# Two vector sums moved to GpSimd, with three reorderings around them, in a chunked complex-decay attention

## The diff under test

Two additions go from DVE to POOL: `half_sums` (128 x 192) for units 1 to 15 and `sums` (128 x 576) for units 2 to 15. POOL waits for `phase_set`, which DVE's `phase` now raises, before the first, and for update 2 of the stage before the second. With this, `squares` and `sums` of a unit are made one stage later than before, in the stage that also takes its roots.

On DVE the first score block is taken out ahead of the second query update; `decay` stands between the two steps of the half angle, and `double 1` between the next two; update 1 no longer stands behind `level_scores 1`; the steps of the magnitude are spread between `double 5` and `update 5`. On ACT `repeat_decay` and `decay_wide` stand ahead of `angle`, and the four query copies ahead of the first block of level 6. On PE `scores(t, 2)` stands ahead of `increments(t - 1)`.

```diff
@@ scalar
-            squares(2)
...
                     act.preload_act_table_set("trig_and_small")
-                    angle(t + 1)
                     repeat_decay(t + 1)
...
                     decay_wide(t - 1)
+                if live(t + 1):
+                    angle(t + 1)
...
-                if live(t + 3):
-                    squares(t + 3)
+                if live(t + 2):
+                    squares(t + 2)
...
                         blocks_out(t, BY_MASK, g)
-                    blocks_out(t, LEVELS, 0)
                 if live(t + 1):
                     for f in range(4):
                         rows_out("q", QT[(t + 1) % 2], t + 1, f)
                 if live(t):
-                    blocks_out(t, LEVELS, 1)
+                    for g in both:
+                        blocks_out(t, LEVELS, g)
@@ gpsimd
+            def half_sums(u):
+                S = by_chunk(sg)
+                pool.wait_ge(s["phase_set"], u)
+                pool.wait_ge(s["turned"], fill_no["phase", u - 1, 1] + 1)
+                pool.tensor_tensor(pt, S[:, :, 0:4:2], S[:, :, 1:4:2], ALU.add).then_inc(s["phase_in"], 1)
+            def sums(u):
+                pool.wait_ge(s["squared"], u + 1)
+                pool.wait_ge(s["den_done"], u)
+                pool.tensor_tensor(m2, sx, sy, ALU.add).then_inc(s["summed"], 1)
+            for t in STAGES[2:]:
+                if live(t + 1):
+                    half_sums(t + 1)
+                if live(t + 2):
+                    pool.wait_ge(s["updated"], update_no(t, 4))
+                    sums(t + 2)
@@ vector
                     first_queries(t, 0)
+                    first_scores(t, 0)
                     first_queries(t, 1)
-                    first_scores(t, 0)
                     first_scores(t, 1)
...
                     residue(t + 1)
-                    half_angle(t + 1)
                     decay(t + 1)
-                if t == 0:
-                    sums(2)
+                    scaled_half(t + 1)
                 if L:
                     double(t, 1)
-                    level_scores(t, 1)
+                if A2:
+                    times_im(t + 1)
+                if L:
                     update(t, 1)
                 if A2:
                     phase(t + 1)
-                    half_sums(t + 1)
+                if L:
+                    level_scores(t, 1)
...
                 if A1:
-                    magnitude(t + 2)
+                    less_squared(t + 2)
                 if L:
                     double(t, 5)
+                if A1:
+                    over_root()
+                if L:
                     update(t, 5)
-                if live(t + 3):
-                    sums(t + 3)
+                if A1:
+                    whole_magnitude(t + 2)
@@ tensor
+                elif L:
+                    pe.wait_ge(s["updated"], update_no(t, 2))
+                    scores(t, 2)
                 if Y:
                     increments(t - 1)
-                if L and t < LAST:
-                    pe.wait_ge(s["updated"], update_no(t, 2))
-                    scores(t, 2)
```

More of the change, by code:

```diff
@@ L179, in attention @@
             squared rooted z_done h_done angle n_done cs_done turn_out r_twice r_wide y_out act_step
-            summed den_done r_done half_done phase_in phi_done rotated updated evacuated states dve_step
+            summed phase_set den_done r_done half_done phase_in phi_done rotated updated evacuated states dve_step
             scored last_out turned inc_done y_filled tri_set zeros_set zeros_out
@@ L575, in magnitude, with less_squared, over_root, whole_magnitude @@
                 tt(of_head(den, h), m, of_head(ax[u % 2], h), ALU.add).then_inc(first_of("den_done", h), 1)
+            def less_squared(u):
+                dve.wait_ge(s["rooted"], u + 1)
+                parts_done.append(step(tt(c0, m2, s2, ALU.subtract)))
+            def over_root():
+                settle(parts_done[-1])
+                parts_done.append(step(tt(c0, c0, w0, ALU.mult)))
+            def whole_magnitude(u):
+                settle(parts_done[-1])
+                step(stt(out=mag, in0=c0, scalar=0.5, in1=s0, op0=ALU.mult, op1=ALU.add))
+                settle()
+                tt(den, mag, ax[u % 2], ALU.add).then_inc(s["den_done"], 1)
             def residue(u, h=None):
@@ L586, in half_angle, with scaled_half, times_im @@
                 tt(of_head(tn, h), z, of_head(raw["im"][u % 2][:, :], h), ALU.mult).then_inc(first_of("half_done", h), 1)
+            def scaled_half(u):
+                settle(residue_done[-1])
+                half_scaled.append(step(stt(out=z1, in0=z1, scalar=-2.0, in1=z0, op0=ALU.add, op1=ALU.mult)))
+            def times_im(u):
+                settle(half_scaled[-1])
+                tt(tn, z1, raw["im"][u % 2][:, :], ALU.mult).then_inc(s["half_done"], 1)
             def decay(u):
@@ L595, in phase @@
                 dve.wait_ge(first_of("angle", h), u + 1)
-                turned_done.append(step(tt(of_head(sg, h), of_head(side, h), of_head(al, h), ALU.mult)))
+                if u:
+                    tt(sg, side, al, ALU.mult).then_inc(s["phase_set"], 1)
+                else:
+                    turned_done.append(step(tt(of_head(sg, h), of_head(side, h), of_head(al, h), ALU.mult)))
             def half_sums(u, h=None):
@@ L636, in first_keys @@
                 tt(pairs(K, 1, 0), pairs(K, 1, 0), pairs(R, 1, 1), ALU.mult).then_inc(s["updated"], 1)
-            e_done, residue_done, turned_done = {}, [], []
+            e_done, residue_done, turned_done, half_scaled, parts_done = {}, [], [], [], []
             def double(u, l):
```

## What the kernel has to compute

```
mag = np.sqrt(a_re * a_re + a_im * a_im)
scale = np.minimum(mag, 0.999) / (mag + 1e-06)
a_re_n, a_im_n = (a_re * scale, a_im * scale)
for t in range(S):
    ar, ai = (a_re_n[:, :, t, :, None], a_im_n[:, :, t, :, None])
    new_re = ar * S_re - ai * S_im
    new_im = ar * S_im + ai * S_re
    kv = np.einsum('bhd,bhe->bhde', k[:, :, t], v[:, :, t])
    S_re, S_im = (new_re + kv, new_im)
    y[:, :, t] = np.einsum('bhd,bhde->bhe', q[:, :, t], S_re)
```

## Baseline

| | us |
|---|---|
| median of 3 runs | 1306.3 |
| lowest, highest | 1304.51, 1306.67 |
| the profiled execution | 1304.98 |
| span of its profile | 1303.2 |

### One profiled run, no edit

One profiled execution on the slowest core, in us unless ns is written; L12 is line 12 of the kernel. 1 busy time (PEld: TensorE's weight loads), 2 busy tenths in 40 slices (PEclk: granted clock), 3 DMA queues, 4 the chain that ended last, 5 costly groups with the idle time before them and its releaser, 6 DMA issues.

```text
span 1303.2 us, 28918 instructions
## 1 busy us (share of the span) xinstructions
PE 1239.5 (95%) x12184; PEld 1082.7 (83%) x12184; DVE 709.6 (54%) x1037; ACT 661.0 (51%) x1236; POOL 177.4 (14%) x163
## 2 busy tenths in 40 slices
PE   6899999999999999999999999999999999999997
PEld 5788888888888888888888888888887899999996
DVE  6999999999999987512112111121123533344442
ACT  8888888888888856122221212212222444444443
POOL 1000000000000000111231412314134111111111
PEclk9999999999999998999999999999999999999999
DMA  7125666655565435300020100000003333344443
GB/s 139 38 56 154 168 185 185 186 157 153 165 167 156 130 104 201 133 25 1 7 44 1 42 8 7 19 1 25 1 7 91 90 113 121 139 140 137 137 143 118
DMA packets 198690, 126.85 MB, mean 97 GB/s; under 512 B 159388, under 2 KB 178627, under 8 KB 198576
## 3 DMA queue, kind: packets, MB, share of 16 engines
q1 hardware_dynamic: 192656, 115.43, 30.3%
q0 software_dynamic: 4352, 9.47, 2.0%
q10 hardware_dynamic: 1568, 0.30, 0.1%
HBM read 73.04 MB, written 53.70 MB: 97 GB/s over the span
## 4 chain that ended last, share of the span: by engine, by line
PE 59%; DMA 0%; issue 0%; POOL 0%; ACT 0%; DVE 0%; POOLq 0%; ACTq 0%
PE m_a L1558 12%; PE m_x L1572 12%; PE m_b L1558 11%; PE e_y L1705 10%; PE e_h L1696 10%; PE m_tr L1593 1%; PE e_tr L1666 1%; PE m_tr L1586 1%; PE m_tr L1579 1%; PE m_x L1671 0%; PE m_a L1603 0%; DMA xs_scratch<-x2s,pos 0%; DMA xe<-xs_scratch 0%; POOL xs_scratch L1351 0%; PE e_tr L1680 0%
## 5 line engine op out<-in xcount | busy, mean ns | idle before, releaser
L1464 DVE TENSOR_TENSOR pr<-asb,m_b 128x512 f32<-128x512 f32 x72 | 49.6, 688 | 333.4 <-ACT asb L1274 333.4
L1274 ACT COPY asb<-m_a 128x512 f32<-128x512 f32 x72 | 42.3, 588 | 345.1 <-PE m_b L1558 345.1
L901 PE MATMUL score<-QK 96*64 96x32 f32 x5376 | 183.7, 225 | 12.3 <-DVE QK L636 4.8
L901 PEld LDWEIGHTS score<-QK 96*64 96x64 f32 x5376 | 171.6, 139 | 27.2 <-DVE QK L636 8.0
L1363 POOL TENSOR_TENSOR pl<-pr,ph 128x512 fp32r<-128x512 f32 x71 | 91.4, 1288 | 332.5 <-ACT ph L1280 332.5
L666 DVE TENSOR_TENSOR QK<-QK,E 96x1536 f32<-96x1536 f32 x75 | 131.6, 1755 | 2.4 <-PE score L901 2.4
L1527 DVE SCALAR_TENSOR_TENSOR hl<-e_h,hh 128x512 fp32r<-128x512 f32 x64 | 44.3, 692 | 147.7 <-ACT hh L1317 147.7
L1696 PE MATMUL e_h<-xeh,early 128*128 128x512 f32 x384 | 119.8, 390 | 0.2 <-DVE xel L1518 0.2
L861 PE MATMUL turn<-msk,arena 128*96 128x128 f32 x576 | 85.4, 283 | 25.0 <-ACT QK L389 12.6
L861 PEld LDWEIGHTS turn<-msk,arena 128*96 128x96 f32 x576 | 56.2, 126 | 43.4 <-ACT QK L389 19.3
L1572 PE MATMUL m_x<-ph,WH 128*128 128x512 f32 x216 | 88.3, 409 | 0.6 <-POOL pl L1363 0.6
(11 more groups left out here) (245 smaller groups left out, 2844.4 us busy)
## 6 DMA issues: line engine op xcount, KB each, us to landing
xs_scratch<-zeros SPq DMA_DIRECT2D x12, 3072.0 KB, 11.3
raw<-w SPq DMA_DIRECT2D x19, 1536.0 KB, 6.9
xe<-xs_scratch SPq DMA_DIRECT2D x8, 768.0 KB
arena<-a_re SPq DMA_DIRECT2D x32, 144.0 KB, 2.7
arena<-k SPq DMA_DIRECT2D x32, 144.0 KB, 2.8
arena<-q SPq DMA_DIRECT2D x32, 144.0 KB, 3.0
vB<-v SPq DMA_DIRECT2D x64, 72.0 KB, 2.7
x_scratch<-y_sb SPq DMA_DIRECT2D x32, 144.0 KB, 2.9
```

The lines of the kernel that those rows point to most:

```text
L901: last = pe.matmul(score[n % 2][CH * g:CH * g + CH, a * HALF:(a + 1) * HALF], KT[i][0:R2, h, c * CH:(c + 1) * CH], x, start=True, stop=True)
L1274: act.copy(asb[:, n % 2, :], ap_[n % 2][:, 0:TW]).then_inc(s["a_out"], 1)
L1464: dve.tensor_tensor(pr[:, n % 2, :], asb[:, n % 2, :], bp_[n % 2][:, 0:TW], ALU.mult).then_inc(s["prod_done"], 1)
```

## Measured

The edit saved 0.92% of the run time.

| | before | changed |
|---|---|---|
| median of 4 runs, us | 1305.57 | 1294.15 |
| lowest, highest | 1304.51, 1306.67 | 1292.62, 1296.12 |
| the profiled execution | 1304.98 | 1294.17 |
| span of its profile | 1303.2 | 1292.3 |

The ratio is 0.9908, with a 95% interval of 0.9895 to 0.992: 11.4 us less, where 13.6 were worked out and 1292.0 was forecast.

What follows compares the result with a forecast made beforehand. DVE was taken to bound the attention stage, a PE and ACT chain some 0.2 us behind. 23.8 + 5.1 = 28.9, plus 0.1 for POOL, made 29.0 a stage; 13.6 us less in total, forecast 1292.0, range 1288 to 1301.

Steps and rivals of the forecast that it cites:

- What bounds the kernel: Attention stage: DVE has hardly a gap, a PE and ACT chain runs close beside; removing the sum alone brings 0.1 us.
- DVE up to update 4: DVE in a stage: block 0.10, half angle 0.22, half sums 0.39 saved, together 0.71; `reduced` at 16.1, update 4 ends 23.4.
- PE and ACT: Chain up to `scores(t, 6)`: PE's 0.57 us wait for the repeated decay goes; start moves from 24.54 to 23.8.
- Behind `scores(t, 6)`: From that product to the next `first_keys`: 5.1 us instead of 5.36; DVE fits inside with 0.2 to spare.
- POOL: POOL's additions, 1.45 and 0.5 us, holding DVE: bounds 0 and 1.68 a stage, 0.1 taken, for `double 3`.
- The sum: Total over stages: 12 times 0.9, plus 0.8, 0.7 and 1.3 for stages 13, 14 and 0, giving 13.6 us.
- Follow-up stalls eat half: Rival, chance 0.17: ACT late or POOL late; 0.3 to 0.7 a stage lost, 4 to 9 us, 1296 to 1301.
- POOL holds DVE: Rival, chance 0.07: predicated copy and scan held, 1.68 a stage; stage 30.3, 0.4 more than 29.9, total 1310.

Runs made afterwards that it cites:

- the version with early fills: Changed kernel with the 3 MB fills of xs_scratch issued ahead of the same stage's a_re and a_im loads: 1291.63 us median, ratio 0.9883 to the kernel before.
- the run that forces a hold of one sum alone: Changed kernel without POOL's wait for update 2 ahead of its 128x576 sum: 1305.84 us (one run), stages of 30.13.
- the run with paired fills: Changed kernel with the twelve xs_scratch fills issued two by two in stages 1 to 6: 1292.77 us median, ratio 0.9896.
- another variant: Changed kernel with PE's second score product, `scores(t, 2)`, behind the increments again: 1312.92 us (one run), stages of 29.72.
- the control: Changed kernel again, with only one load at the end of SyncE's program now asserting its bounds: 1295.6 us median of 5, ratio 0.9913.

## Afterwards

### Why the prediction was right

**What bounds the kernel.** Shown: the sum alone brings 0.07 us a stage (0.1 said), and the stage follows what moves `reduced`: half sums back, 0.39 for 0.39; the copy first, 0.23 for 0.21; `angle` first, 1.01 for 0.99.

**DVE up to update 4.** `reduced` came at 16.09 (16.1 said). The step of 0.71 holds. Its parts in the rows: 0.10 for the score block (L611 starts 4.41 into the stage, before it was 4.51), 0.25 for the half angle (239.62 to 242.76, before 246.99 to 250.38; 0.22 said), 0.39 for the half sums. The first two were not undone alone.

**PE and ACT.** They followed, as the wait of 0.57 was removed, by the order on ACT (1.01 a stage where undone) and on PE (0.77). I had named the second only in passing, as something PE does meanwhile; it is as needed as the first, because update 1 waits for that product. These figures don't add up to the gain: each is what is lost when one of several conditions fails.

**Behind `scores(t, 6)`.** It starts at 23.78 (23.8 said). The term behind it was a little too small: 5.1 said, 5.17 measured (5.18 in stage 7). The freed query copies are worth the 0.07 that I gave them, but they bring 5.24 down to 5.17; both the run with the block put back and the kernel with the sum alone moved have 5.24. I had taken the 0.07 off the 5.17 of stage 14, where no roots delay the copies and it was not there to be had. That DVE fits inside with 0.2 to spare is the wait of 0.21 in front of each stage.

**POOL.** I took 0.1, between 0 and 1.68; `double 3` shows 0.05. This and the 5.1 miss in opposite directions, so 28.95 lies nearer to the forecast 29.0 than each term alone would give. The lower end was right for the reason given: scan and predicated copy keep their times beside POOL, and the operation with two SBUF inputs, put beside it on purpose, is held for 1.23. The Trainium skill's rule ("SBUF — State Buffer", Who interferes with whom) is borne out in both halves, 1.57 against 0.34 for two SBUF inputs and 1.03 against 1.02 for the copy. That the copy with its mask does not contend is what these rows add, with one limit: in every run copy and scan start ahead of POOL, and that POOL then is not held is the evidence. A copy or scan that starts behind a running addition was not seen; the short operation of 0.30 was. POOL's durations were estimated at 1.45 and 0.5 and measured at 1.40 and 0.59: the small one takes longer than a proportion to columns gives. Its inputs are strided, too, and what part of the 0.09 is due to that no run separates.

**The sum.** The stage is 28.95, 0.95 less, where I had put 0.9; stages 13 and 14 gave 0.84 and 0.79 (0.8 and 0.7 said), stage 0 1.15 (1.3 said). By these the total would have been 14.2, and the version with early fills, which has no such waits, is 14.4 under the kernel before. The term that was off is "stages 1 to 12: 12 times 0.9, 10.8": they gave 8.2 in the profiled run. It carried the irregular stages of the kernel before over unchanged, 0.8 us in excess of 29.9, and had no term for the waits of PE in stages 8 to 10, which now cost 3.9 us. Their rows stood in the trace before, at 0.69 and 0.47; I had not asked what they were. They grew because PE comes to the place sooner while the fill does not. In stages 9 and 10 PE reached the matmul 11.2 and 11.4 us behind the fill's issue before, and 10.8 and 10.4 after; it goes on 11.8 to 12.0 us behind the issue in all four. Within the stage PE is 0.9 earlier (20.6 instead of 21.5 in stage 9); the fill goes out at 9.84 and 9.85, and went out at 10.35 and 9.75 before. That the total came within 2.2 us of 1292.0 owes nothing to a knowledge of these waits.

**The rivals.** "Follow-up stalls eat half" was priced at 4 to 9 us lost, 1296 to 1301. The loss was 2.2 of 13.6, under its range, and by a mechanism that it did not name: ACT's lateness cost nothing. "POOL holds DVE" was priced at 0.4 us a stage over the kernel before; the run that forces a hold of one sum alone came to 0.23 over it.

### What to carry to other kernels

An addition given to GpSimd cost VectorE nothing beside operations that take one input from PSUM, and held one with both inputs in SBUF for 1.23 us. So its start is worth tying by a semaphore to a place of the first kind; started as soon as its data were there, it cost 1.2 us a stage and with that the whole gain. Before taking work off an engine that looks full, look for the wait that would come next: the sum was worth 0.07 us until the chain behind it had been shortened. And when the rhythm of stages changes, look at what runs beside them by another clock, large DMAs above all: a fill moved ahead by 8 us gave back 2.5 to 4 us without touching any engine.

### What the runs showed of the hardware

A wait of PE of 0.3 to 1.7 us, which no semaphore explains, appears at fixed matmuls while a 3 MB DMA at about 400 GB/s is running or within 2 us of its end, and vanishes when the DMA is issued elsewhere. In all 20 cases a 16 KB packet of the instruction queue q8 starts 2.2 to 2.7 us before PE goes on, and behind a single fill it comes 11.6 to 13.9 us after the one before it, where 7 is usual. So PE most likely waits for instructions that stand behind the large DMA.

The wait's own length can be the smaller part. After waits of 1.46 and 1.47 us the same kernel lost 5.0 and 2.3 us in the stage, since the granted clock fell to 0.5 for a while; after 0.59 in the run with paired fills 4.7, and after 1.73 in another variant two stages lost 10 us. After 1.22 and 1.28 the clock stayed. This is a likely reason why the changed kernel's times spread over 4.6 us in the control's five runs and over 2.5 with the early fill.
